# Splitting one more group of weights in the scan's last turn, and reordering the weight jobs of the first dense tile

### Which function is being tuned?

```python
# r, k, v, w, a, b: (4, 8, 768, 40); a recurrence over 768 steps per head
for t in range(S):
    y[:, :, t] = einsum('bhd,bhde->bhe', rt, state)
    Sa = einsum('bhde,bhe->bhd', state, at)
    state = state * wt[:, :, None, :] - einsum('bhd,bhe->bhde', Sa, bt) + einsum('bhd,bhe->bhde', vt, kt)
x = y.transpose(0, 2, 1, 3).reshape(3072, 320)
x = ((x @ w_a) * (x @ w_b)) @ w_out             # 320 -> 1536 -> 320
p = domain_probs / (domain_probs.sum(-1, keepdims=True) + 1e-9)
for e in range(4):                              # 320 -> 1024 -> 320
    out += p[:, e:e+1] * (maximum(x @ w1[e], 0) @ w2[e])
```

### What was edited?

One more group of a and b weights (group 6) is a job of the scan's last turn: ScalarE's jobs 12 and 13 come at its end, GpSimd's after the subtraction of group 3. In the order of jobs behind it, an output weight now stands ahead of the a and b weights of its group. After group 4 five jobs are handed out in place of three, and later turns three each, so that the b weight of group 7 is made after group 4, that of group 8 after group 5, and so on. The load of the second tile's x is issued after job 26 in place of job 16, and its split (ScalarE and GpSimd) comes at group 8 in place of group 4.

```diff
-W_EARLY = 6
+W_EARLY = 7
+X_EARLY = 8
 JOBS_EARLY = 2 * W_EARLY
...
             act_ut(act, m, 1)
-            act_job(act, 10, None)
-            act_job(act, 11, None)
+            for i in range(10, JOBS_EARLY):
+                act_job(act, i, None)
...
         jobs1 = [(k, f) for f in range(W_EARLY) for k in "ab"] + [("o", f) for f in range(F_EARLY)]
         for f in range(W_EARLY, G1):
-            jobs1 += [("a", f), ("b", f), ("o", f + F_EARLY - W_EARLY)]
+            jobs1 += [("o", f + F_EARLY - W_EARLY), ("a", f), ("b", f)]
         jobs1 += [("o", f) for f in range(G1 + F_EARLY - W_EARLY, G1)]
...
-                if f == 4 and split:
+                if f == (X_EARLY if early else 4) and split:
                     act_split1(act, t + 1, 1 - par, early)
...
         def jobs_start(job):
             def run(f):
-                at = JOBS_EARLY + 2 + 3 * (f - F_EARLY)
-                for i in range(at, min(at + 3, NJ1)):
+                at = JOBS_EARLY + 3 * (f - F_EARLY) + (2 if f == F_EARLY else 4)
+                for i in range(at, min(at + (5 if f == F_EARLY else 3), NJ1)):
                     job(i, None)
             return run
...
                 for i in (6 + 2 * f, 7 + 2 * f):
-                    if i < JOBS_EARLY:
-                        pool_job(pool, i, None)
+                    pool_job(pool, i, None)
...
-                if f == 4 and split:
+                if f == (X_EARLY if early else 4) and split:
                     pool_split1(pool, t + 1, 1 - par)
...
                 sp_job(sp, i, None)
-                if i == JOBS_EARLY + RAWS:
+                if i == JOBS_EARLY + 3 * RAWS:
                     sp_tile(sp, 1, sp_ahead.some)
-                if i == JOBS_EARLY + 2 * RAWS:
+                if i == JOBS_EARLY + 4 * RAWS:
                     sp.dma_start(pr[:, :, :].rearrange("p a c -> p (a c)"), dp).then_inc(d["dp"], 16)
```

### What did one profiled run look like?

How to read it: one execution, slowest core, us unless ns; L and a number is a source line. 1 busy time by engine, 2 the same in 40 slices (tenths; PEclk the granted TensorE clock), 3 DMA queues, 4 the chain that set the end, 5 groups by cost and what they waited for, 6 DMA issues and landing times.

```text
span 1722.7 us, 51232 instructions
## 1 busy us (share of the span) xinstructions
PE 1633.1 (95%) x22056; PEld 1450.9 (84%) x22056; DVE 647.7 (38%) x1246; ACT 567.0 (33%) x1245; POOL 427.7 (25%) x376
## 2 busy tenths in 40 slices
PE   4899999999998877999999989999999999999998
PEld 4788888888887666888888879999999999999997
DVE  6677777777784110111111112222222222222222
ACT  3454445445444422322222322123212321232121
POOL 4211221221120344323323441014101410141010
PEclk9899999999999888999999999999999999999999
DMA  5123323322321331000100100002000200010000
GB/s 149 36 73 94 88 65 85 102 67 73 94 62 32 98 89 56 19 1 19 37 0 0 42 18 9 1 1 64 5 1 0 63 4 0 0 49 15 15 31 30
DMA packets 65818, 72.59 MB, mean 42 GB/s; under 512 B 22477, under 2 KB 56782, under 8 KB 65638
## 3 DMA queue, kind: packets, MB, share of 16 engines
q1 hardware_dynamic: 65638, 69.88, 14.2%
HBM read 61.99 MB, written 7.86 MB: 41 GB/s over the span
## 4 chain that ended last, share of the span: by engine, by line
PE 92%; ACT 2%; issue 2%; DVE 1%; POOL 1%; DMA 1%; SPq 1%; DVEq 0%; POOLq 0%; ACTq 0%
PE hps L1260 36%; PE ops L1270 9%; PE ops L1269 9%; PE ops L1268 9%; PE level L318 4%; PE level L305 4%; PE state L362 2%; PE back L421 2%; PE back L333 2%; PE state L408 1%; PE back L408 1%; PE front L263 1%; PE front L271 1%; PE front L255 1%; PE front L292 1%
## 5 line engine op out<-in xcount | busy, mean ns | idle before, releaser
L1260 PE MATMUL hps<-xh,wab 128*128 128x512 f32 x1680 | 450.2, 398 | 23.7 <-POOL wab L1247 18.2
L1260 PEld LDWEIGHTS hps<-xh,wab 128*128 128x128 f32 x1680 | 310.9, 191 | 77.7 <-POOL wab L1247 19.8
L1586 DVE SCALAR_TENSOR_TENSOR hl<-hps,hh 128x512 fp32r<-128x512 f32 x192 | 132.8, 692 | 494.9 <-ACT hh L1459 494.9
L1260 PE MATMUL hps<-xl,wab 128*128 128x512 f32 x1008 | 287.2, 394 | 0.4 <-DVE xl L1640 0.4
L1459 ACT ACTIVATE hh<-hps 128x512 fp32r<-128x512 f32 x192 | 115.0, 599 | 502.1 <-PE hps L1260 502.1
L1270 PE MATMUL ops<-wab,hl 128*128 128x320 f32 x768 | 237.3, 309 | 0.0
L1269 PE MATMUL ops<-wab,hh 128*128 128x320 f32 x768 | 237.1, 309 | 0.0
L1268 PE MATMUL ops<-wab,hh 128*128 128x320 f32 x768 | 236.5, 308 | 0.0
L1260 PEld LDWEIGHTS hps<-xl,wab 128*128 128x128 f32 x1008 | 191.6, 190 | 42.9 <-DVE xl L1640 0.9
L1128 DVE TENSOR_TENSOR ab<-asb,hps 128x512 f32<-128x512 f32 x72 | 49.5, 688 | 356.6 <-ACT asb L1433 356.6
L1661 POOL TENSOR_TENSOR xl<-x,xh 128x1536 fp32r<-128x1536 f32 x23 | 80.8, 3512 | 412.2 <-ACT xh L1414 412.2
(11 more groups left out here) (143 smaller groups left out, 2394.2 us busy)
## 6 DMA issues: line engine op xcount, KB each, us to landing
rkb<-in_kb SPq DMA_DIRECT2D x64, 120.0 KB
raw<-in_w SPq DMA_DIRECT2D x32, 192.0 KB, 2.3
raw<-in_w2e SPq DMA_DIRECT2D x32, 160.0 KB, 2.3
vu<-in_vtok SPq DMA_DIRECT2D x64, 60.0 KB, 2.3
wn<-in_wflat SPq DMA_DIRECT2D x16, 240.0 KB, 5.3
rz<-in_rT SPq DMA_DIRECT2D x32, 120.0 KB
ry<-in_rT SPq DMA_DIRECT2D x64, 60.0 KB
uv<-in_vT SPq DMA_DIRECT2D x32, 120.0 KB
```

The lines of the kernel that those rows point to most:

```text
L1260: i = nc.tensor.matmul(hps[:, bank, :], w[:, k, :], (xl if low else xh)[par][:, x, :], start=(q == 0), stop=(q == len(PASSES) - 1))
L1586: nc.vector.scalar_tensor_tensor(out=hl[:, f % 4, :], in0=hps[:, f % 4, :], scalar=0.0, in1=hh[:, f % 4, :].bitcast(F32), op0=ALU.max, op1 ...
```

### What were the times without the change?

| | |
|---|---|
| median of three runs | 1718.62 us |
| profiled execution | 1724.43 us, span 1722.7 us, mean granted clock 0.981 |
| TensorE matmul busy | 1633.1 us, 95% |
| VectorE, ScalarE, GpSimd busy | 647.7, 567.0, 427.7 us |
| granted clock, 604 to 616 us | 0.72 |
| granted clock, 616 to 650 us | 0.90 (TensorE busy 24.56 of 34 us) |
| granted clock, 650 to 690 us | 0.87 (TensorE busy 31.22 of 40 us) |
| granted clock, 690 to 760 us | 1.00 (TensorE busy 70.00 of 70 us) |
| GpSimd, one job for half a group (a or b), 629 to 670 us | 0.72 + 0.45 us, with the gap 1.3 |
| GpSimd, one output job | 0.87 us |
| GpSimd, x split of tile 1 | 3.44 us, at 623.75 us |

### What was predicted before the run?

TensorE was taken as bound by late-rounded weights in the first dense tile: 75.3 us against 46.8 plus 2 for a slow start leaves 26 to gain, less 2 for a remaining wait. Forecast 1694 us, range 1687 to 1705.

### What happened to the run time?

New time over old: 0.9866, so faster.

| | before | after |
|---|---|---|
| median of four runs | 1716.91 us (1715.03 to 1725.58) | 1695.32 us (1692.77 to 1699.14) |
| ratio | | 0.9866, 95% interval 0.9825 to 0.9908 |
| profiled execution, span | 1722.7 us | 1691.2 us |
| TensorE starts group 4 | 609.84 us | 605.24 us |
| groups 4 to 11 of the first tile | 75.28 us | 48.57 us |

The last three rows add up to the span. They are read from the starts of TensorE's matmuls: group 4, the first group of the second tile (685.12 us before, 653.81 us after), and the end. The tile gave 26.7 us. The 4.6 us by which group 4 starts earlier lie within the scatter of the scan: the kernel before, run again, started group 4 at 604.03 us.

What follows compares the result with a forecast made beforehand.

Steps and rivals of the forecast that it cites:

- The sum: First dense tile, groups 4 to 11: 46.8 us at full pace plus about 2 for a slow start, against 75.3 before.
- The slow matmuls hang on the waits: First dense tile: after a wait for weights, five TensorE matmuls took 2.30 us, against 1.31 in the undisturbed tile.
- GpSimd as the next limit: First dense tile: GpSimd needs 4.7 us per turn, below 5.40; the second tile's x split adds 3.4 once.
- The way to the other side: ScalarE's five jobs at group 4 wait for late raw loads, TensorE still waits, x comes late; near 1724 us, no own chance.

### Why was the prediction right?

**The main cause.** The gain is that weights of the first dense tile are made more than one turn ahead of their use. Before, a group's b half was made only after the hidden values of the group just before it, so each turn was a round trip through ScalarE, VectorE and GpSimd with TensorE waiting at its end: 18.2 us of waits and 8.5 us of slower work in a tile of 75.28 us, both gone in the 48.57 us after. The lead is the number of turns between the one that makes a weight and the group that uses it; the tile is the time from TensorE's start of group 4 to its start of the second tile. With everything else of the change kept, a lead of one turn alone brought the waits and the slow matmuls back (69.44 us). All eight traces side by side:

| kernel | lead, turns | waits for weights in the tile, us | the tile, us |
|---|---|---|---|
| before | 1 | 18.2 | 75.28 |
| before, second trace | 1 | 17.3 | 76.30 |
| only the second tile's x moved | 1 | 15.8 | 72.39 |
| the whole change, jobs handed out late again | 1 (from group 7) | 12.8 | 69.44 |
| only group 6 made early | 2 | 2.5 (output weights) | 50.39 |
| only the new order and five jobs at group 4 | 2 | 2.5, and 1.0 for an output weight | 51.20 |
| the whole change | 3 | none | 48.57 |
| the whole change, the second tile's x back at group 4 | 3 | none | 48.55 |

Most of it is won with the second turn of lead. That is why either half of the change alone (group 6 made in the scan's last turn, or the new order with five jobs at group 4) is worth nearly the whole, and why the halves don't add up: 24.9 and 24.1 us of the tile alone, 26.7 together. In those two traces group 4 happened to start at full clock, which saves up to 1.9 us; counted with the slow start of the others, the halves are worth about 23 and 22 us.

**The sum, term by term.** It was reckoned that the tile would take 46.8 us at full pace (eight groups of 5.40 and two second products more of 1.8) and 2 us for the slow start of group 4: 48.8 us. It took 48.57. Another 2 us had been left for a wait that would remain; none did. The gain in the tile was 26.7 us, which splits into the 18.2 us of waits and 8.5 us of slower work: counted without the waits, the stretches of groups 6, 9, 10 and 11 took 9.45, 7.26, 7.29 and 7.13 us, where after they took 7.15 (group 6, with two second products) and 5.40 each. Those are 7.8 of the 8.5; groups 7 and 8 took 5.72 and 5.71 us, 0.3 more each. The starts of groups 6, 7, 10 and 11 in the kernel before:

```profile
629.67 2.50 PE L1260 MATMUL hps<-xh,wab 128*128 128x512 f32 x5 [5.31 <-POOL wab L1247]
...
640.32 1.44 PE L1260 MATMUL hps<-xh,wab 128*128 128x512 f32 x5 [1.20 <-POOL wab L1247]
...
667.77 2.25 PE L1260 MATMUL hps<-xh,wab 128*128 128x512 f32 x5 [2.92 <-POOL wab L1247]
...
677.99 2.23 PE L1260 MATMUL hps<-xh,wab 128*128 128x512 f32 x5 [2.93 <-POOL wab L1247]
```

**The slow matmuls hang on the waits.** It was said that matmuls run slower after the wait. In the kernel before, five matmuls of group 6 took 2.50 us behind a wait of 5.31 us, against 1.30 without a wait; the granted clock from 628 to 632 us was 0.50, that is the lower of TensorE's two levels, 1.2 GHz in place of 2.4. After the change it was 1.00 in all of that stretch. These two lines are the windows of before and of after (engine busy times, then the granted clock, the DMA share and GB/s):

```profile
628.00:632.00 4.00, 2.33 (x6) 1.87 (x7) 0.00 (x0) 0.00 (x0) 3.54 (x6) 0.50 0.22 55
```

```profile
628.00:632.00 4.00, 4.00 (x23) 3.57 (x22) 0.69 (x1) 0.60 (x1) 2.12 (x4) 1.00 0.80 241
```

The Trainium skill, on the page "TensorE: Matmul & The Clock Gate", section "HAM oscillation — how this bites in real kernels", describes the same pattern: a wait for data between two pieces of work makes the clock fall, so that each piece starts at the lower clock. This case's traces agree in the main, but not for every piece: with a lead of one turn, 17 of the 19 groups behind a wait of 2.87 us or more began slow and two did not, and none of the six did behind the shorter waits for weights (0.78 to 1.72 us). In all, 18.2 us of waits came with 8.5 us of slower work; in a second trace of the kernel before, 17.3 us came with 10.5.

**GpSimd as the next limit.** It was reckoned at 4.7 us for a turn, below 5.40. The turn of group 5 after the change took it 4.7 us, and while it had weights to make, its waits for the next hidden values were 0.3 to 2.5 us, so it kept the lead. The second tile's x split took 3.50 us once and delayed nothing that TensorE waited for.

**The way to the other side** was that ScalarE's five jobs at group 4 hold up its queue while a raw load comes late. That wait is there: before the last of the five, ScalarE stood 3.00 us for the raw b weight of group 7, until 618.09 us. But group 5's products ended only then (its copy began at 618.51), and the weight was ready by 620.03 us, for a group that began at 626.84. It cost no wait of TensorE, so this way never came about.

**From the tile to the time.** The medians differ by 21.6 us, the profiled spans by 31.5, the tile by 26.7. The start of group 4 scattered between 600.40 and 610.52 us over eight traces, the kernel before itself giving 609.84 and 604.03, while the time behind the tile stayed within 1036.88 to 1037.58 us. The two more jobs in the scan's last turn didn't lengthen it: from the rounding of the first x to group 4 it took 36.4 us before (573.46 to 609.84) and 36.5 after (568.76 to 605.24), and 35.9 to 36.5 over all eight traces, while that rounding itself began anywhere from 564.51 to 574.16 us. So the scatter lies in the scan, ahead of everything that was changed. The interval of the ratio (0.9866, 0.9825 to 0.9908), which is 15.8 to 30.0 us of the 1716.91 before, holds the tile's 26.7 us. Which wait or clock of the scan makes the scatter was not tried. Because of this scatter the medians of the two halves alone, 1687.76 and 1688.31 us, do not show that a half is better than the whole: their tiles were 1.8 and 2.6 us longer even with group 4 at full clock, and the intervals of their ratios (0.9767 to 0.9893 and 0.9771 to 0.9889) overlap that of the whole change.

**What was luck.** The forecast of 1694 us took 24.5 us off the 1718.62 us then known. That it lies 1.3 us from the measured median is partly luck: the tile gave 2.2 us more than was reckoned, the median fell by 21.6, and the four runs of a kernel lie 10.6 us (before) and 6.4 us (after) apart. The sum for the tile (48.8 against 48.57 us) is the part that was right on its merits.

### What carries over to other kernels?

Where a loop makes its operand in the turn just before its use, after a result of the same loop, count the round trip and not the busy shares: here GpSimd needed 4.7 us of a turn of 5.4, and still TensorE waited 2.9 us before four of the eight groups. One more turn of lead won most of it here, and it came about as well from a head start ahead of the loop as from a burst of jobs in its first turn. Such a wait can be worth more than its length in the profile, since the work behind it may run at the lower clock: here the waits and the slower work together were 1.5 times the waits.

### What was unexpected of the hardware?

The lower clock behind a wait is not a fixed price. Of 17 groups that began after a wait of 2.87 to 2.93 us in the four traces with a lead of one turn, 15 had slow first matmuls (2.23 to 2.50 us for five) and two did not (1.42 us); behind the six waits for weights of 0.78 to 1.72 us none was slow. No run here shows what decides it. Nor does the clock always fall during the wait: before group 9 of the kernel before it was granted in full to the end of the wait (1.00 from 654.68 to 657.57 us); it was still 1.00 until 657.80, after the matmuls had begun again at 657.59, and 0.50 from 658.20 on.

Group 4, always behind a wait of about 1.06 us, began slow in six of the eight traces (2.47 us for five matmuls) and at full clock in two (1.38 us). That wait is not the cause: in the six the granted clock was already 0.50 in the scan's last matmuls ahead of it, and in the two it was 1.00. The scan's last four matmuls of one kind in the kernel before, and in the kernel with only group 6 made early:

```profile
608.34 0.43 PE L424 MATMUL back<-ry,sd 104*40 104x64 f32 x4
```

```profile
599.05 0.28 PE L424 MATMUL back<-ry,sd 104*40 104x64 f32 x4
```
